# Scale and bias of the exponentials on GpSimd, its other work in one portion per query tile

**Profiler page.** The page is one execution under the profiler, slowest core; times in us unless marked ns, Lnnn a source line. Parts: engine busy times, 40 slices in busy tenths (PEclk is TensorE's granted clock), DMA queues, the critical chain, the costliest instruction groups (busy, mean ns, idle before and its releaser), DMA issues.

```text
span 774.7 us, 12110 instructions
## 1 busy us (share of the span) xinstructions
PE 726.2 (94%) x3868; PEld 621.9 (80%) x3869; DVE 452.0 (58%) x951; ACT 336.9 (43%) x636; POOL 136.8 (18%) x174
## 2 busy tenths in 40 slices
PE   4999999999999999999999999999649989999994
PEld 4899998999998878888888888888537778888883
DVE  6999999899999744454433344333654672222221
ACT  4787878777887632333212222222123641121210
POOL 4344334433352000000000000000011221211111
PEclk9999999999999999999999999999859999999997
DMA  7455545464454120002000010000156530111110
GB/s 168 106 148 150 139 119 151 124 174 125 117 144 112 46 75 1 1 0 75 36 1 0 1 55 0 1 2 1 54 194 253 192 122 27 44 43 48 41 41 26
DMA packets 37516, 61.11 MB, mean 79 GB/s; under 512 B 5903, under 2 KB 17887, under 8 KB 37472
## 3 DMA queue, kind: packets, MB, share of 16 engines
q1 hardware_dynamic: 34832, 52.80, 23.5%
q0 software_dynamic: 2400, 7.34, 2.8%
q10 hardware_dynamic: 240, 0.39, 0.2%
HBM read 38.18 MB, written 9.96 MB: 62 GB/s over the span
## 4 chain that ended last, share of the span: by engine, by line
PE 88%; DVE 5%; DMA 2%; issue 2%; SPq 1%; ACT 1%; POOL 0%; DVEq 0%; POOLq 0%; ACTq 0%
PE ps L1207 54%; PE ps L1262 8%; PE ps L1277 8%; PE ps L1249 4%; PE ps L1250 4%; PE ps L1291 3%; PE ps L1227 2%; PE ps L1484 1%; PE ps L1398 1%; PE ps L1460 1%; DVE neg_max L708 1%; DMA kq_lo<-kq_hi 1%; PE ps L1387 1%; DVE pt_lo L723 1%; PE ps L1448 1%
## 5 line engine op out<-in xcount | busy, mean ns | idle before, releaser
L1207 PE MATMUL ps<-x_parts,w_in_hi 128*128 128x512 f32 x384 | 118.4, 390 | 0.0
L785 DVE TENSOR_TENSOR g_sb<-g_sb 128x512 f32<-128x512 f32 x48 | 33.2, 692 | 142.2 <-ACT g_sb L1090 142.2
L1026 ACT ACTIVATE probs<-ps,row_bias,row_scale 128x768 f32<-128x768 f32 x96 | 95.3, 992 | 21.5 <-DVE row_bias L714 21.3
L1038 ACT ACTIVATE pt_hi<-ps 128x384 fp32r<-128x384 f32 x192 | 84.5, 490 | 33.7 <-PE ps L1262 32.0
L708 DVE TENSOR_REDUCE neg_max<-ps 128x1 f32<-128x768 f32 x96 | 91.4, 952 | 10.8 <-PE ps L1250 10.6
L723 DVE TENSOR_TENSOR pt_lo<-ps,pt_hi 128x384 fp32r<-128x384 f32 x192 | 97.1, 547 | 0.8 <-ACT pt_hi L1038 0.8
L1090 ACT ACTIVATE g_sb<-ps 128x512 f32<-128x512 f32 x48 | 28.7, 598 | 151.3 <-PE ps L1207 151.3
L1262 PE MATMUL ps<-ident,probs 128*128 128x128 f32 x576 | 83.9, 281 | 2.2 <-DVE pt_lo L723 2.2
L1207 PEld LDWEIGHTS ps<-x_parts,w_in_hi 128*128 128x128 f32 x384 | 72.0, 188 | 14.9
L1262 PEld LDWEIGHTS ps<-ident,probs 128*128 128x128 f32 x576 | 65.0, 142 | 21.0 <-issue 15.1
L1207 PE MATMUL ps<-w_sb,xe_hi 128*128 (+1 forms) x224 | 74.3, 414 | 5.4 <-DVE xe_lo L958 2.9
(11 more groups left out here) (179 smaller groups left out, 1217.8 us busy)
## 6 DMA issues: line engine op xcount, KB each, us to landing
w_raw<-in_moe_w SPq DMA_DIRECT2D x12, 1024.0 KB, 7.7
w_in_raw<-in_moe_w_in SPq DMA_DIRECT2D x16, 256.0 KB, 3.1
w_out_raw<-in_moe_w_out SPq DMA_DIRECT2D x16, 256.0 KB, 3.2
kq_raw<-in_q SPq DMA_DIRECT2D x16, 192.0 KB, 3.8
v_nat<-in_v SPq DMA_DIRECT2D x16, 192.0 KB, 3.4
x_pairs<-x_pair SPq DMA_DIRECT2D x8, 384.0 KB, 2.4
x_rows<-x_sb SPq DMA_DIRECT2D x12, 256.0 KB, 2.0
kq_raw<-in_k SPq DMA_DIRECT2D x15, 192.0 KB, 3.8
```

The costliest lines, as they stand in the source:

```text
L785: nc.vector.tensor_tensor(g_sb[:, m, :], g_sb[:, m, :], g_sb[:, m, :], ALU.mult).then_inc(g_step, 1)
L1026: nc.scalar.activation(probs[:, m, :].rearrange("p (c n) -> p c n", c=2), banks(2 * m, 2), ACT.Exp, bias=row_bias[:, m:m + 1], scale=row_s ...
L1038: nc.scalar.activation(pt_hi[:, c, a * HT:(a + 1) * HT, x * P:(x + 1) * P], ps[:, 4 + a, 0:HALF].rearrange("p (k n) -> p k n", n=P), ACT.C ...
L1207: ins = nc.tensor.matmul(out, stationary[a], moving[b], start=first and (a, b) == passes[0], stop=last and (a, b) == passes[-1])
```

**Old kernel.**

| | before |
|---|---|
| time, median of 3 runs | 775.77 us (775.72 to 776.77) |
| the profiled execution's own time | 776.48 us |
| its span in the trace | 774.7 us |
| TensorE busy, whole span | 726.2 us (94%) |
| VectorE / ScalarE / GpSimd busy, whole span | 452.0 / 336.9 / 136.8 us |
| busy from 180 to 220 us: PE / DVE / ACT / POOL | 39.74 / 37.25 / 31.91 / 17.93 of 40 us |
| GpSimd waiting to split the next head's keys, 20 to 335 us | 126.0 us, 14 times |

**Reference program.**

```python
q_bits = (np.einsum('bhsd,dk->bhsk', q, proj) > 0).astype(np.int64)
k_bits = (np.einsum('bhsd,dk->bhsk', k, proj) > 0).astype(np.int64)
...
mask = q_bucket[:, :, :, None] == k_bucket[:, :, None, :]
scores = scale * np.matmul(q, k.transpose(0, 1, 3, 2))
scores = np.where(mask, scores, -1000000000.0)
scores = scores - np.max(scores, axis=-1, keepdims=True)
attn = np.exp(scores)
attn = attn / (np.sum(attn, axis=-1, keepdims=True) + 1e-09)
return np.matmul(attn, v).astype(np.float32)
```

**Modification.** The row maximum stays on VectorE. The scale and the bias, two instructions on one column of 128 rows, go to GpSimd, which waits for the maximum of each tile in turn. GpSimd's other work, until now one run per head, is cut into portions, and after each tile's scale and bias at most one portion follows: the weights at tile 1 (for head 0 at tile 2), the values of the next head at tile 3, the first part of the keys and queries of the head after that at tile 4, the second at tile 5. The constants are made ahead of everything else.

```diff
--- before.py
+++ after.py
@@ -242,7 +242,8 @@
         hash_done = sem("hash_done")
         bits_done = sem("bits_done")
         scores_ready = sem("scores_ready")
-        stats_step = sem("stats_step")
+        max_done = sem("max_done")
+        scale_done = sem("scale_done")
         stats_ready = sem("stats_ready")
         exp_done = sem("exp_done")
         pt_ready = [sem(f"pt_ready{a}") for a in range(2)]
@@ -510,7 +511,17 @@
                 steps[0] += 1
                 ins.then_inc(pool_step, 1)
 
-            def qk(h):
+            def statistics(g):
+
+                m = slice(g % 2, g % 2 + 1)
+                pool.wait_ge(max_done, g + 1)
+                nc.gpsimd.tensor_scalar(row_scale[:, m], neg_max[:, m], MASK / 2, SCALE, ALU.is_lt, ALU.mult)\
+                    .then_inc(scale_done, 1)
+                pool.wait_ge(scale_done, g + 1)
+                nc.gpsimd.tensor_tensor(row_bias[:, m], neg_max[:, m], row_scale[:, m], ALU.mult)\
+                    .then_inc(stats_ready, 1)
+
+            def qk_hi(h):
 
                 j = h % 2
                 pool.wait_ge(qk_loaded[j], 32 * (h // 2) + 32)
@@ -518,6 +529,9 @@
 
                     pool.wait_ge(scores_ready, NT * (h - 2) + NT)
                 nc.gpsimd.tensor_copy(kq_hi[:, j, :], kq_raw[:, j, :]).then_inc(qk_rounded[j], 1)
+
+            def qk_lo(h):
+                j = h % 2
                 pool.wait_ge(qk_rounded[j], h // 2 + 1)
                 nc.gpsimd.tensor_tensor(kq_lo[:, j, :], kq_raw[:, j, :], kq_hi[:, j, :].bitcast(f32), ALU.subtract)\
                     .then_inc(qk_split[j], 1)
@@ -574,16 +588,23 @@
 
                 nc.gpsimd.memset(slot_tokens[:, :], N).then_inc(consts_ready, 1)
 
+            constants()
             pool.wait_ge(first_bits, 1)
-            qk(1)
-            v_parts(0)
-            constants()
-            share_of_w_in(0)
-            for h in range(1, NH):
-                if h + 1 < NH:
-                    qk(h + 1)
-                share_of_w_in(h)
-                v_parts(h)
+            qk_hi(1)
+            qk_lo(1)
+            for g in range(NT * NH):
+                h, t = g // NT, g % NT
+                statistics(g)
+                if g == 1:
+                    v_parts(0)
+                if t == (1 if h else 2):
+                    share_of_w_in(h)
+                elif t == 3 and h + 1 < NH:
+                    v_parts(h + 1)
+                elif t == 4 and h + 2 < NH:
+                    qk_hi(h + 2)
+                elif t == 5 and h + 2 < NH:
+                    qk_lo(h + 2)
             pool.wait_ge(w_step, 2 * NH)
             pool.sem_inc(w_in_split, 1)
 
@@ -706,13 +727,7 @@
                 m = slice(g % 2, g % 2 + 1)
                 dve.wait_ge(scores_ready, g + 1)
                 nc.vector.tensor_reduce(neg_max[:, m], banks(2 * (g % 2), 2), AX.XY, ALU.max,
-                                        negate=True).then_inc(stats_step, 1)
-                dve.wait_ge(stats_step, 2 * g + 1)
-                nc.vector.tensor_scalar(row_scale[:, m], neg_max[:, m], MASK / 2, SCALE, ALU.is_lt, ALU.mult)\
-                    .then_inc(stats_step, 1)
-                dve.wait_ge(stats_step, 2 * g + 2)
-                nc.vector.tensor_scalar(row_bias[:, m], neg_max[:, m], row_scale[:, m], None, ALU.mult)\
-                    .then_inc(stats_ready, 1)
+                                        negate=True).then_inc(max_done, 1)
 
             def probs_lo(g):
                 c, x = g % NT // HT, g % HT
```

**After the run.** New time over old: 1.0424, so slower.

| | before | after |
|---|---|---|
| time, median of 5 runs each | 775.77 us (775.37 to 776.77) | 808.49 us (807.96 to 809.45) |
| span of the profiled execution | 774.7 us | 806.7 us |

The ratio is 1.0424 (95% interval 1.041 to 1.0438): the change made the kernel 32.7 us slower. Nearly all of it was lost in the attention stage. In the chain of work that ended last, the first products of the next layer begin at 270.92 us in the trace before and at 302.62 us after, 31.7 us later, and the spans differ by 32.0 us.

A forecast was written before the change was run, and what follows sets the result against it. TensorE was taken to set the attention stage's pace, its transposes waiting on VectorE. 775.8 - 12 (that wait) + 1 (later first statistics) + 3 (hash-bit transfers) = 767.8 us, range 763.5 to 773.5.

The forecast's parts named there:

- should be absorbed: Attention stage: GpSimd's 0.65 us from maximum to exponential, and more behind a 1.9 us portion, hidden by exponentials running two tiles ahead.
- the way to a slower time: GpSimd, in order, holds exponentials behind its portions or a late weight transfer, 0.5 us each: about 779 us; slower 0.13.
- VectorE's relief: Scale and bias, 0.33 us per tile, leave VectorE's order; TensorE's transposes lose 12 us of their 15.1 us wait.
- the price of GpSimd's two instructions: Two dependent one-column instructions with handovers: 0.65 us from maximum to exponential on GpSimd, where VectorE needs about 0.45 us.
- the transfers that give a part back: Chain of small transfers placing hash bits does not shrink with the tiles; every second head saves about half: 3 us lost.

**Why the prediction was wrong.**

The main cause of the 32.7 us: at 14 heads GpSimd stood 2.5 us at its portion of work for the next head's values, for products that TensorE had not made yet (35.6 us together), with the scale and bias of the head's tile 4 behind it. The exponentials of that tile, ScalarE's save of the values' products behind them, and then TensorE waited in turn (35.1 us). With a third buffer for the split values, which takes only that wait away, the kernel took 770.44 us; with the portion moved to a later tile, where the wait is already met, 768.61 us. The kernel before took 776.67 us beside these two, and 775.77 us beside the 808.49 us of the change. The groups of GpSimd's first instruction of that portion, before and after (count | busy us, mean ns | idle before, releaser):

```profile
L532 POOL CAST v_split<-v_nat 128x384 fp32r<-128x384 f32 x16 | 8.1, 504 | 0.0
...
L546 POOL CAST v_split<-v_nat 128x384 fp32r<-128x384 f32 x16 | 8.1, 504 | 35.6 <-PE ps L1292 35.6
```

- **Wrong: that the delays on GpSimd's way "should be absorbed".** This is the step that failed. The portions were priced by their busy time, 1.9 us at most, and the two tiles by which the exponentials run ahead were set against that, so the sum had nothing for this delay. The portion for the values is 1.5 us of work, but ahead of it stands a wait on TensorE. Before, GpSimd came to it late in each head's run, when it was met, so that trace showed no idle time for it (0.0 above), and the prediction left it out. After the change GpSimd reaches this portion right behind the statistics of tile 3, which run two tiles ahead of the products. The lead of two tiles did not absorb the wait: it is why GpSimd was there before TensorE had made the products. The term put at nothing was worth about 38 to 40 us (808.49 us against 770.44 and 768.61 us without the wait).
- **Right in kind, wrong in size: the way to a slower time.** The prediction named GpSimd, in its order, holding the exponentials behind a portion or a late weight transfer, 0.5 us per head, about 779 us. The hold was behind a portion, but by the wait ahead of it and not by its length: 2.5 us, and a head grew from 15.5 to 17.45 us.
- **Right: VectorE's relief.** The transposes were forecast to lose 12 us of their wait of 15.1 us; it fell to 1.4 us, and the maximum reaches the subtractions in 0.88 us instead of 1.32 us. With scale and bias back on VectorE and the portions kept, the wait was 15.5 us again and the time 775.91 us, that of the kernel before (776.67 us there).
- **Right: the price of GpSimd's two instructions.** Forecast from maximum to exponentials were 0.65 us; 0.62 us were measured in the trace after, where GpSimd was free. They take 224 and 190 ns.
- **Right in total, wrong in place: the transfers that give a part back.** The chain of small transfers that places the hash bits was forecast to cost 3 us, at every second head. In the two kernels without the wait TensorE's weight load waits for it at 15 heads, 5.3 and 5.9 us together, where the kernel before waited 2.5 us at three heads: 2.8 and 3.4 us more.
- **Not foreseen: the clock.** After four of the 14 waits the granted clock fell to 0.50 for some 3 us. Three of these heads can be measured from one split of the values to the next and took 19.05 us instead of 17.45 us; with the fourth taken alike this is 4 x 1.6 = 6.4 us.

The books close roughly. 14 heads x (17.45 - 15.5) us = 27.3 us and 6.4 us for the clock make 33.7 us; less the 1.6 us by which two heads of the trace before exceeded 15.5 us (16.79 and 15.80 us, from one split of the keys to the next), that is 32.1 us against a difference of the spans of 32.0 us.

Without the wait the forecast gain of 8.0 us would have been near: 8.1 us were measured with the portion later and 6.2 us with the third buffer. That the total fits is partly luck: the transposes' wait fell by some 13.7 us and the wait for the transfers grew by about 3 us, which alone would make more than 10 us. Where the other 2 to 5 us went no run shows.

**What to carry to other kernels.**

When a short, urgent step is moved into the queue of an engine that works in order, list every wait of the work that will stand before it, and ask at each when it is met at the new place, not how long the work is. A wait that a trace shows as zero is zero only at its present place; it can be made harmless by another buffer or by a later place, and here either removed the whole loss. An idle engine can wait 96.0 us at no cost, as GpSimd did for the same products with scale and bias back on VectorE, and 35.6 us at a cost of 32.7 us: what counts is what stands behind the wait.

**What the runs showed of the hardware.**

TensorE's clock did not answer alike to like waits. All 14 long waits of TensorE in the kernel after lasted about 2.5 us, but only after four of them, such as that which ended at 97.17 us, did the granted clock fall from 1.00 (2.4 GHz) to 0.50 (1.2 GHz). There TensorE was busy without a break before the wait (2.00 of 2 us from 92 to 94 us) and again after it, but so it was around the wait at 114 to 116 us, after which the clock stayed (1.73 of 2 us from 112 to 114 us, up to where that wait begins). At the lower level six transposes took 1.27 us up to the next product (98.66 to 99.93 us) instead of 0.65 us (127.63 to 128.28 us). The Trainium skill (TensorE: Matmul & The Clock Gate, Part 1: The HAM clock gate) names these two levels and says that the lower is the default which activity releases; the rows agree on the levels, and what told the four waits from the others no run here shows.

The 192 new small instructions on GpSimd did not visibly slow VectorE: the maximum took 956 ns in the mean (952 ns before), the subtraction 551 ns (547 ns).
